# Turning by TensorE in the first five blocks and the last, and a new order of row turns, lists and scatters, in an attention and expert kernel

## The diff under test

TensorE turns the rows of block 0 (from a regrouped copy by ScalarE) and h of blocks 1 to 4 and 42 as well (from a copy of relu(h) that ScalarE writes regrouped); before, VectorE did. In the loop VectorE rounds the rows of block b+1 after the first eight turns of h, not after ten, and turns the rows of block b+2 after the last turn of h, while ScalarE rounds the first half of h. The list of blocks (row and expert of each) is made with one block per partition and turned at the end, not in one partition with 45 x 8 elements. In the routing, the last turn's two choices come ahead of the placing of the turn before, ranks have banks of their own, the part of the noise that does not need the logarithm is made ahead of it, and fewer matmuls are issued to keep TensorE busy. GpSimd splits six chunks between the last 24 scatters, in place of ten; the zeroing of rows and the queue of weight loads move with it. In the last block the squares of h are turned inside the down pass of the block before.

The diff, cut to its core:

```diff
@@ -424,26 +431,25 @@
...
                 load_w(n)
 
             sp.wait_ge(x_sent_first, 16 * FIRST_SENT)
             sp.sem_inc(first_landed, 1)
-            for n in range(CHUNKS + RING, CHUNKS + RING + 3):
-                load_w(n)
+            load_w(CHUNKS + 4)
+            load_w(CHUNKS + 5)
             sp.wait_ge(x_sent_early, 16 * EARLY_SENT)
             sp.sem_inc(early_landed, 1)
-            for n in range(CHUNKS + RING + 3, CHUNKS + RING + 7):
-                load_w(n)
+            load_w(CHUNKS + 6)
             sp.wait_ge(x_sent_mid, 16 * MID_SENT)
             sp.sem_inc(mid_landed, 1)
-            for n in range(CHUNKS + RING + 7, CHUNKS + RING + 9):
-                load_w(n)
+            load_w(CHUNKS + 7)
+            load_w(CHUNKS + 8)
             sp.wait_ge(x_sent_late, 16 * LATE_SENT)
             sp.sem_inc(first_landed, 1)
             sp.sem_inc(early_landed, 1)
             sp.sem_inc(mid_landed, 1)
-            for n in range(CHUNKS + RING + 9, 2 * CHUNKS):
+            for n in range(CHUNKS + 9, 2 * CHUNKS):
                 load_w(n)
@@ -562,35 +570,36 @@
                 send_rows(0, rows[at:at + 3])
                 split_chunk(n)
             rows = rows_of(1)
-            n = 0
-            for at in range(0, len(rows), 3):
-                send_rows(1, rows[at:at + 3])
-                if at + 3 < len(rows):
-                    pool.wait_ge(x_sent_first, 16 * FIRST_SENT)
-                    split_next(1, n, second_chunk(n), 2 * STAGE)
-                    n += 1
+            send_rows(1, rows[0:3])
+            pool.wait_ge(x_sent_first, 16 * FIRST_SENT)
+            split_next(1, 0, second_chunk(0), 2 * STAGE)
+            send_rows(1, rows[3:6])
+            split_next(1, 1, second_chunk(1), 2 * STAGE)
+            send_rows(1, rows[6:10])
             rows = rows_of(2)
-            for at in range(0, len(rows), 2):
-                send_rows(2, rows[at:at + 2])
-                pool.wait_ge(x_sent_early, 16 * EARLY_SENT)
-                split_next(1, n, second_chunk(n), 2 * STAGE)
-                n += 1
+            send_rows(2, rows[0:3])
+            split_next(1, 2, second_chunk(2), 2 * STAGE)
+            send_rows(2, rows[3:6])
+            split_next(1, 3, second_chunk(3), 2 * STAGE)
+            send_rows(2, rows[6:8])
             rows = rows_of(3)
-            for at in range(0, len(rows), 2):
-                send_rows(3, rows[at:at + 2])
-                if at:
-                    pool.wait_ge(x_sent_mid, 16 * MID_SENT)
-                split_next(1, n, second_chunk(n), 2 * STAGE)
-                n += 1
+            send_rows(3, rows[0:1])
+            pool.wait_ge(x_sent_early, 16 * EARLY_SENT)
+            split_next(1, 4, second_chunk(4), 2 * STAGE)
+            send_rows(3, rows[1:4])
+            split_next(1, 5, second_chunk(5), 2 * STAGE)
+            send_rows(3, rows[4:6])
 
             def await_last_use(s):
 
                 end = pool.value_load(block_end[0:1, bass.ds(s - 2, 1)], min_val=1, max_val=BLOCKS)
                 pool.wait_ge(blocks_done, end)
 
-            pool.wait_ge(x_sent_mid, 16 * MID_SENT)
-            pool.wait_ge(x_sent_late, 16 * LATE_SENT)
-            for c in range(n, CHUNKS):
+            for c in range(6, CHUNKS):
+                if c == 9:
+                    pool.wait_ge(x_sent_mid, 16 * MID_SENT)
+                if c == 13:
+                    pool.wait_ge(x_sent_late, 16 * LATE_SENT)
                 split_next(1, c, second_chunk(c), 2 * STAGE)
             pool.wait_ge(lists_ready, 1)
@@ -680,11 +689,14 @@
                     pe.wait_ge(split, 1)
                 pe.wait_ge(probs_copied, t + 1)
                 pe.wait_ge(v_pooled, 2 * (BATCHES_OF[t][1] + 1))
-                if t >= 1:
+                if t == TILES - 1:
+                    pe.wait_ge(centred, TILES)
+                elif t >= 1:
                     pe.wait_ge(rows_made, t)
+                to = last_mixed if t == TILES - 1 else mixed
                 for toks, b in halves_of(t):
                     for h in range(HEADS):
-                        mm = pe.matmul(mixed[toks, h // 4, h % 4, :], probsT[:, t % 2, h, toks],
+                        mm = pe.matmul(to[toks, h // 4, h % 4, :], probsT[:, t % 2, h, toks],
                                        v_pool[:, b % 2, h, :], start=True, stop=True)
@@ -692,18 +704,25 @@
 
                 n = TURNS[r]
                 pe.wait_ge(picks_ready, r + 1)
-                if r >= 1:
+                if r == 1:
                     pe.wait_ge(slots_ready, r)
-                pe.matmul(ranks[:, 0:n, :], before[:, :], picked[:, 0:n, :], start=True, stop=True)
+                if r == 2:
+                    pe.wait_ge(rows_made, TILES - 1)
+                to, to_totals = ranks_of[r], totals_of[r]
+                pe.matmul(to[:, 0:n, :], before[:, :], picked[:, 0:n, :], start=True, stop=True)
                 for s in range(1, n):
-                    pe.matmul(ranks[:, s:n, :], ones[:, :], picked[:, 0:n - s, :],
+                    pe.matmul(to[:, s:n, :], ones[:, :], picked[:, 0:n - s, :],
                               start=False, stop=True, skip_group_check=True)
-                pe.matmul(totals, ones[:, :], picks_sum[:, :], start=True, stop=True,
+                pe.matmul(to_totals, ones[:, :], picks_sum[:, :], start=True, stop=True,
                           skip_group_check=True).then_inc(ranked, 1)
 
             for step in range(TILES + 2):
                 if step < TILES:
                     score(step)
+                if step in RANK_AT:
+                    if step == RANK_AT[0]:
+                        pe.wait_ge(consts_made, MADE)
+                    rank(RANK_AT.index(step))
                 if step in VMAP_AT:
                     if step == VMAP_AT[0]:
                         pe.wait_ge(v_to_made, 3)
@@ -749,12 +765,18 @@
                                      w_split[:, hi], w_split[:, lo], k == 0, k == KD - 1)
                     mm.then_inc(h_summed, 1)
 
-            def turn_first_h():
-                pe.wait_ge(h_relued, 2)
+            def turn_first_rows():
+                pe.wait_ge(x_regrouped, 1)
+                for k in range(KD):
+                    mm = pe.transpose(ps[:, XT_BANK, k * P:(k + 1) * P], h_sb[:, k * P:(k + 1) * P], ident[:, :])
+                mm.then_inc(xs_turned, 1)
+
+            def turn_h(b, nth):
+                pe.wait_ge(h_relued, nth * 2 + 2)
                 for n in range(2):
                     for k in range(4):
-                        mm = pe.transpose(ps[:, HT_BANK + n, k * P:(k + 1) * P], h_sb[:, (4 * n + k) * P:(4 * n + k + 1) * P],
-                                          ident[:, :])
+                        mm = pe.transpose(ps[:, HT_BANK + n, k * P:(k + 1) * P],
+                                          h_sb[:, (4 * n + k) * P:(4 * n + k + 1) * P], ident[:, :])
                     mm.then_inc(h_turned, 1)
 
@@ -804,6 +826,8 @@
                         add_mixed(1)
                     if k % 4 == 0:
                         pe.wait_ge(hT_split, b * 2 + k // 4 + 1)
+                    if with_turn and k == KF // 2:
+                        turn_h(b + 1, LISTED_BY)
                     hi, lo = (bass.ds(base + (part * STAGE + W2 + k * D), D) for part in range(2))
                     mm = halves3(ps[:, LAST_Y_BANK if last else Y_BANK, :], hT_hi[:, k, :], hT_lo[:, k, :],
@@ -814,18 +838,27 @@
             def expert_of(b):
                 return pe.value_load(block_expert[0:1, bass.ds(b, 1)], min_val=0, max_val=EXPERTS - 1)
 
-            up(0, 0, True)
-            turn_first_h()
+            turn_first_rows()
+            up(0, 0, False)
+            turn_h(0, 0)
             down(0, 0, True)
             pe.wait_ge(lists_ready, 1)
-            up(1, expert_of(1))
+            up(1, expert_of(1), False)
+            turn_h(1, 1)
             for b in range(2, LISTED_BY):
+                up(b, expert_of(b), False)
+                down(b - 1, expert_of(b - 1), False)
+                if b == LISTED_BY - 1:
+                    turn_late()
+                turn_h(b, b)
+            up(LISTED_BY, expert_of(LISTED_BY), False)
+            down(LISTED_BY - 1, expert_of(LISTED_BY - 1), False)
+            with pe.Fori(LISTED_BY + 1, BLOCKS - 1) as b:
                 up(b, expert_of(b))
                 down(b - 1, expert_of(b - 1), False)
-            turn_late()
-            with pe.Fori(LISTED_BY, BLOCKS) as b:
-                up(b, expert_of(b))
-                down(b - 1, expert_of(b - 1), False)
+            up(BLOCKS - 1, expert_of(BLOCKS - 1))
+            down(BLOCKS - 2, expert_of(BLOCKS - 2), False, False, True)
+            pe.wait_ge(xs_turned, BLOCKS + 1)
             down(BLOCKS - 1, EXPERTS - 1, False, True)
             add_late(1)
@@ -1023,47 +1056,50 @@
                 act.dma_start(y_blocks[bass.ds(b * P + P, P), :], y_sb[:, :]).then_inc(y_out, 16)
 
```

(134 more changed lines are left out.)

112 lines of the change are left out of this document (60 added, 52 removed).

## The computation

```python
# attention: batch, n_heads, seq, head_dim = 4, 8, 576, 64
k_p = k.reshape(B, H, Sp, pool, D).mean(axis=3)          # pool = 8
v_p = v.reshape(B, H, Sp, pool, D).mean(axis=3)
scores = scale * np.matmul(q, k_p.transpose(0, 1, 3, 2))
attn = softmax(scores)
x = np.matmul(attn, v_p)                                 # as 2304 tokens x 512

# experts: N, D, E, F = 2304, 512, 8, 1024
noisy_logits = x @ w_gate + np.log1p(np.exp(x @ w_noise)) * noise
top2, top2_w = the two largest per token, softmax of their logits
for e in range(E):
    for k in range(2):
        mask = top2[:, k] == e
        h = np.maximum(x[mask] @ w1[e], 0.0)
        out[mask] += top2_w[mask, k, None] * (h @ w2[e])

# dense: d_ff = 2048
h = out @ w_in
return np.maximum(0.01 * h, h) @ w_out
```

## The kernel as it stood

| | |
|---|---|
| median of 3 runs | 1045.19 us (1040.34 to 1045.74) |
| profiled execution, its own time | 1042.48 us |
| span of the profile | 1040.8 us |
| TensorE matmul busy | 996.2 us (96%), 4710 instructions |
| VectorE busy | 675.8 us (65%) |
| GpSimd busy | 398.7 us (38%) |
| ScalarE busy | 246.9 us (24%) |
| mean granted TensorE clock | 0.977 of full speed |
| VectorE's turns of h (L1325) | 672 of 466 ns, 313.1 us |

### Its profile

One profiled execution on the slowest core, in us unless ns is written; L12 is line 12 of the kernel. 1 busy time (PEld: TensorE's weight loads), 2 busy tenths in 40 slices (PEclk: granted clock), 3 DMA queues, 4 the chain that ended last, 5 costly groups with the idle time before them and its releaser, 6 DMA issues.

```text
span 1040.8 us, 16475 instructions
## 1 busy us (share of the span) xinstructions
PE 996.2 (96%) x4710; PEld 824.3 (79%) x4711; DVE 675.8 (65%) x1324; ACT 246.9 (24%) x455; POOL 398.7 (38%) x453
## 2 busy tenths in 40 slices
PE   5998778999999999999999989999999999999998
PEld 5998566787887887877887778888888888888886
DVE  6877667999899899899899894533333323332222
ACT  4533111111211211211211112322222222222222
POOL 6578891190918374564728038501001000000000
PEclk9988689999999999999999999999999999999999
DMA  8945552161534344352526135310111001001001
GB/s 308 335 168 197 192 198 68 60 181 60 164 98 145 97 140 122 102 160 82 161 77 179 47 101 147 87 41 24 38 41 41 21 21 61 21 1 41 0 1 41
DMA packets 72792, 105.82 MB, mean 102 GB/s; under 512 B 9520, under 2 KB 32176, under 8 KB 72752
## 3 DMA queue, kind: packets, MB, share of 16 engines
q1 hardware_dynamic: 35456, 63.59, 19.5%
q10 hardware_dynamic: 31536, 22.82, 6.9%
q0 software_dynamic: 5760, 18.88, 5.4%
HBM read 77.21 MB, written 28.05 MB: 101 GB/s over the span
## 4 chain that ended last, share of the span: by engine, by line
PE 46%; DVE 38%; issue 8%; ACT 3%; DMA 2%; DVEq 1%; ACTq 1%; SPq 0%; POOL 0%; POOLq 0%
DVE ps L1325 27%; PE ps L734 13%; PE ps L735 13%; PE ps L736 13%; DVE hT_lo L1346 3%; DVE xs_lo L1312 3%; PE ps L687 3%; ACT hT_hi L1000 2%; PE ps L663 2%; DVE ps L1320 2%; PE ps L673 1%; DMA xs<-x_sorted 1%; PE ps L837 1%; PE ps L728 1%; DVEq L1469 0%
## 5 line engine op out<-in xcount | busy, mean ns | idle before, releaser
L1325 DVE STREAM_TRANSPOSE ps<-ps 32x256 f32<-32x256 f32 x672 | 313.1, 466 | 15.1 <-PE ps L736 0.2
L553 POOL TENSOR_TENSOR w_split<-w_raw,w_split 128x512 fp32r<-128x512 f32 x144 | 186.2, 1293 | 12.0
L1532 DVE TENSOR_TENSOR g_sb<-h_small,ps 128x512 f32<-128x512 f32 (+1 forms) x80 | 50.7, 634 | 192.5 <-ACT h_small L1117 192.3
L551 POOL TENSOR_SCALAR w_split<-w_raw 128x512 fp32r<-128x512 f32 x144 | 91.5, 636 | 191.8 <-PE ps L736 191.4
L734 PE MATMUL ps<-w_split,xs_hi 128*128 (+1 forms) x344 | 141.7, 412 | 15.2 <-DVE xs_lo L1312 13.9
L734 PE MATMUL ps<-w_split,hT_hi 128*128 (+1 forms) x344 | 134.9, 392 | 3.8 <-DVE hT_lo L1346 3.8
L736 PE MATMUL ps<-w_split,xs_lo 128*128 (+1 forms) x344 | 137.3, 399 | 0.0
L735 PE MATMUL ps<-w_split,xs_hi 128*128 (+1 forms) x344 | 137.2, 399 | 0.0
L735 PE MATMUL ps<-w_split,hT_hi 128*128 (+1 forms) x344 | 134.4, 391 | 0.0
L736 PE MATMUL ps<-w_split,hT_lo 128*128 (+1 forms) x344 | 134.3, 390 | 0.0
L610 POOL DMA_INDIRECT y_in<-y_blocks,y_rows x36 | 34.9, 970 | 250.0 <-DVE x L1485 200.8
(11 more groups left out here) (176 smaller groups left out, 1363.3 us busy)
## 6 DMA issues: line engine op xcount, KB each, us to landing
w_raw<-in_wall_dram SPq DMA_DIRECT2D x160, 256.0 KB, 2.7
xs<-x_sorted ACTq DMA_DIRECT2D x176, 64.0 KB, 2.2
y_blocks<-y_sb ACTq DMA_DIRECT2D x43, 256.0 KB, 2.0
k_raw<-in_kT_dram SPq DMA_DIRECT2D x16, 288.0 KB, 5.3
q_sb<-in_qT_dram SPq DMA_DIRECT2D x18, 256.0 KB, 4.9
v_raw<-in_vT_dram SPq DMA_DIRECT2D x16, 288.0 KB, 5.2
out_dram<-h_sb SPq DMA_DIRECT2D x10, 256.0 KB, 2.0
x_sorted<-zero_rows SPq DMA_DIRECT2D x9, 256.0 KB, 4.0
```

The lines of the kernel that those rows point to most:

```text
L551: pool.tensor_scalar(hi, w_raw[:, a, :], 1.0, 0.0, ALU.mult, ALU.add).then_inc(split_hi, 1)
L553: pool.tensor_tensor(lo, w_raw[:, a, :], hi.bitcast(F32), ALU.subtract).then_inc(split, 1)
L1325: ins = dve.transpose(ps[a * QUAD:(a + 1) * QUAD, HT_BANK:HT_BANK + 2, :] .rearrange("p n (k t i) -> p (n k) t i", t=QUADS, i=QUAD)[:, :, ...
L1532: dve.tensor_tensor(g_sb[:, f % 2, 0:n], h_small[:, f % 2, 0:n], ps[:, H2_BANK + f % 2, 0:n], ALU.max).then_inc(g_made, 1)
```

## Timing with the edit

Faster: a run takes 2.9% less time than it did.

| | before | after |
|---|---|---|
| median | 1042.76 us (1039.69 to 1045.74, 4 runs) | 1011.62 us (1010.28 to 1013.5, 4 runs) |
| ratio | | 0.9706, 95% interval 0.9679 to 0.9733 |
| span of the profile | 1040.8 us | 1008.6 us |
| TensorE's granted clock | 0.977 | 0.989 |
| VectorE's turns of h | 672, 313.1 us | 592, 275.8 us |

The change takes 31 us off. The page after: first the span, then the chain that ended last by engine and by line, then the costliest groups of VectorE and GpSimd (busy us, mean ns of one, idle before).

The account below looks back on a forecast made before the run. VectorE was taken to bound the expert loop, TensorE close behind. Loop 11 us, start 12 us (block 1 about 5, up passes 7) and last block 2 us sum to 25 off 1043.5: 1019 us, 8 in 10 between 1011 and 1033.

Parts of the forecast that it names:

- The loop: Expert loop: row transpose of block b+2 (0.73 us) fits VectorE's 0.67 us wait; 0.3 us per block, 37 blocks, 11 us.
- Rows rounded earlier: Expert loop: next rows rounded after eight transposes instead of ten, ready before TensorE asks; counted within the loop's 11 us.
- The first blocks: Up passes 1 to 5, 13.3 us apart: with TensorE turning h, about 12 us or less, 7 us in all.
- Block 1 about 5 us earlier: Start: placing moves into VectorE's 3.47 us wait, fewer splits between scatters, row load ahead of second rounding; about 5 us.
- Fewer splits between scatters: Start: with the row load ahead of the second rounding, helps bring block 1 about 5 us earlier; no size of its own.
- The last block: Last block no longer waits for VectorE's 16 transposes: 2 us.
- The other side: ScalarE copies and VectorE's row wait delay each down pass some 0.2 us, start gives nothing: 1051 us; slower 0.03.

## Afterwards

### Why the prediction was right, and where it was short

It said 1019 us, from 1011 to 1033; 1011.62 us were measured, 0.6 us inside the edge of the range. The direction held, and so did the mechanism of the loop and of TensorE's turns; the gain was 31 us, not 25, and that it stayed in the range owes something to luck, since one term was less than half of what came. By the spans of the profiles 32.2 us were gained: 11.2 up to block 1 (5 forecast), 6.5 from block 1 to 5 (7), 12.45 in the loop (11), 3.7 at the last block (2), less 1.65 in the dense network (0).

Two causes are shown by putting them back alone, and they are about equal. With the loop's old order on VectorE the changed kernel took 1026.8 us, 15.1 more, and with h of blocks 1 to 4 turned by VectorE again 1024.7 us, 13.1 more. Fewer weight splits between the scatters follow with 4.9. These sum to more than 31 us: the effects are not independent, as the loop shows below.

**The loop.** The prediction said that VectorE set the pace of 11.22 us, that its row turn of 0.73 us would vanish in its wait of 0.67 us for ScalarE, and that TensorE would then bind at about 10.9 us, for 11 us in all. It holds. In the trace after, the up passes are 10.88 us apart, 48 matmuls 0.2265 us apart, which is 12.45 us over 37 blocks. The cleanest run is the old kernel with the new loop order alone: 1028.4 us, 15.1 less, and by its trace 12.0 us less in the 37 blocks and 2.2 less at the last block. Put back alone in the changed kernel, the old order costs 10.1 us in the 37 blocks, since VectorE enters the loop with a lead and TensorE keeps the fast pace for the first six; another 6.4 us of that trace lie in the dense network, where TensorE stands 4.1 us for a gather and then runs at half the clock (0.50 from 626 to 630 us). The Trainium skill, page "TensorE: Matmul & The Clock Gate", section "Back-to-back issue gap", gives 216 ns as the gap of isolated matmuls of 512 columns and 131 ns for a sustained stream of weight loads and matmuls; the traces here show 226.5 ns sustained, so only the first is near, and the measurement decides.

**Rows rounded earlier.** The prediction also counted on the next rows being rounded after eight turns of h in place of ten. This did nothing. With only that undone the kernel took 1012.7 us at the same pace of 10.86 us; with it kept and the row turn put back, 1024.4 us at 11.21 us and with VectorE's wait of 0.66 us again. TensorE's gap of 0.38 us before each up pass was not a cost of its own, but the slack of an engine that VectorE paced.

**The first blocks.** TensorE's turns of h should let up passes 1 to 5 follow at 12 us or less in place of 13.3, "7 us in all"; four distances at 12 us make only 5.2, and 7 would need 11.55. They went from 53.2 to 46.7 us, 11.7 us each, 6.5 in all. With h of blocks 1 to 4 turned by VectorE again, block 5 began 11.2 us later. VectorE's 16 pieces are 7.5 us a block, and while rows are awaited only a part of it shows; the larger share, 6.6 us, arises up to block 3, whose rows VectorE turns only behind h of blocks 1 and 2. The prediction did not see that VectorE in these blocks also lists the rows of y (3.1 us) and places the late ones (2.8 us), in series with its turns, which cost 3.3 us more up to block 5. TensorE's turn takes all of this out of the path. The Trainium skill, page "VectorE: DVE Perf Modes", section "Rules for kernel authors", says to use TensorE for a full 128x128 transpose where the destination can be PSUM, and the traces agree: eight such squares take 0.8 us on TensorE, while the same h takes VectorE 16 pieces of 0.47 us.

**Block 1 about 5 us earlier.** This is the term that was mis-sized: its up pass began at 126.9 in place of 138.1 us, 11.2 earlier. From the last attention tile to block 0 came 4.7. The prediction put this down to VectorE's wait of 3.47 us for the last ranks, into which the placing of the turn before moves; by the trace with the placing put back that is worth 1.0 us (10.76 against 9.75 us). With it put back the wait was 1.16 us: most of the old wait was TensorE running 14 matmuls that nobody reads, mostly at half the clock, ahead of the ranks, and the change issues 11 and starts them earlier. From block 0 to block 1 came only 1.25. The missing part is 5.25 us in the attention, where the prediction saw no gain at all. Neither the place of the zeroing (1012.0 us with it put back) nor the split of one VectorE instruction in two (1011.3 us) explains it. Putting back the order of ranks and first loads gave 1016.2 us, with times from 1011.4 to 1020.0 and the last tile 6.9 us later in its trace; this is the likely cause, but not settled. How much of the 5.25 us reaches the end is not shown either: that trace, with its late attention, is of an execution of 1012.7 us.

**Fewer splits between scatters.** Right in kind: with the old ones back the kernel took 1016.5 us, 4.9 more, and the row turns of blocks 2 and 3 came 3.2 and 6.0 us later. Since blocks 2 and 3 wait for their rows, a later block 0 is mostly forgiven: with the old order of ranks and loads block 0 began 6.7 us later, and block 6 only 2.6.

**The last block.** Forecast 2 us, measured 3.7 from its up pass to the dense network. The new loop order gives it 2.2 alone, and TensorE's turn on top of all the rest 0.5; the other 1.1 us stay open. The term was credited to TensorE's turn, and most of it comes without. 1.65 us were then lost, as the dense network waits for the gather of its third tile.

**The lists by partitions** are off the path: with their chain made 2.4 us longer, the load of block 1 is asked for no later, and the time is 1011.5 us.

**The other side.** It was feared that copies on ScalarE and the row wait on VectorE would hold the down pass. Nothing of that is in the loop: up and down passes follow each other 0.23 us apart.

### What to carry to other kernels

When an engine's chain contains its own wait for another engine, the cheapest gain is an independent piece of about that length put into the wait; the pace then falls until the next engine binds, and no further (here from 11.22 to 10.88 us, with the first engine's own chain at 10.86). Where one engine carries both the bulk work and the bookkeeping of a start-up, move the bulk work to an engine that does it in a fraction of the time, since both then leave the path. Two parts of a change that free the same wait, like the loop order and the last block here, should be counted once. And before an engine's wait is filled, it is worth reading what the engine waited for was doing: here most of 3.47 us went when idle-time matmuls got out of the way of the ones that counted.

### What was not expected of the hardware

- TensorE's granted clock fell to half (0.50, 1.2 GHz) for 3 to 11 us in the attention before 96 us, twice in the three traces with the old order of ranks and loads, once or not at all in the others, and at different places from trace to trace; in the kernel before, from 56 us, after TensorE had stood 1.4 us, and in the changed one at 84 us, after it had been busy 3.7 of 4 us. Where matmuls in its waits kept it at 1.00 from 44 to 96 us, the attention was no shorter (99.28 against 99.71 us to the last tile, with 8 us at 0.57 in the latter): what the clock gave, the added matmuls took: in the trace of the changed kernel with one placing of the routing put back, the clock was at 1.00 over the same stretch without them, and the last tile came at 96.95 us.
- The same VectorE instruction, with both inputs in SBUF, took from 0.17 to 1.24 us on 128x24 to 128x48 elements. In all eight cases beside a weight split on GpSimd it ended 0.05 to 0.08 us after the split; the sum that replaces it, with one input in PSUM, took 0.18 to 0.27 us in the midst of a split.
- Block 0's rows were rounded between 108.6 and 112.1 us in the traces of six kernels whose programs are the same up to there, while the pace of TensorE in the four of them that have the new place of the row turn was 10.88 us in each, once the loop was under way.
